# A product of two tiles goes from VectorE to GpSimd, and two out-projections change places, at the end of a causal mix with two FFNs

## The chip, the cores and the metric

One Trainium2 chip, one NeuronCore. The metric is the device time of one execution in microseconds (us). The kernel is written by hand in engine queues with semaphores: each engine runs its own program in order, and every hand-over is a semaphore count that one engine raises and another waits for.

## The reference

```python
# x: (2, 4096, 192), weight_gen: (2, 4096, 8, 7)
x = attn(x, weight_gen)           # softmax over 7 taps, causal mix of 7 rows; then 8192 tokens x 192
h = x @ w_in1                     # 192 x 2048
x = (h * (1 / (1 + exp(-h)))) @ w_out1            # FFN1, 2048 x 192
h = x @ w_in2                     # FFN2
P = a[0] + a[1]*h + a[2]*h**2 + a[3]*h**3
Q = 1 + abs(b[0])*abs(h) + abs(b[1])*h**2
out = (P / (Q + 1e-6)) @ w_out2
```

## The kernel before

The 8192 tokens are cut in 16 blocks (`NB`) of 512 tokens. In each block each FFN is done in 8 steps (`STEPS`), and a step is 256 of the 2048 hidden features: an in-projection (`in1`, `in2`) fills a hidden tile of 128 x 1024 in PSUM (`h1`, `h2`; in some steps `y2` is lent for it), the gate is computed on it, and an out-projection (`out1`, `out2`) adds the gated step to an output tile (`y1`, `y2`). An out-projection of one step is 16 matmul records in the trace, an in-projection 10.

The FFN2 gate of one step, as the engines share it:

- ScalarE: `square` (L490, the square of h, tile `sq`), `slope` (L500, the linear term, tile `num`), `scaled_abs` (L507, tile `den`), later `root` (L515) and `root_squared` (L520), which give a first estimate of 1/Q in `inv`. `estimate` is root, then root_squared.
- VectorE: `numerator_start` (L637, num = num * sq), `numerator_end` (L645, num = h * a + num), `denominator` (L654, den = sq * b + den), then `refine_start` (L661), `refine_end` (L666) and `divide` (L673), which improve the estimate and make the gated step for the out-projection.
- TensorE: in2 of a step waits until numerator_end has read the hidden tile that it overwrites; out2 waits for divide.
- GpSimd does four small set-up instructions at the start (L297 to L301) and nothing afterwards.

The buffers of a gate: `num` and `den` have four slots, `sq` and `inv` two. So `square` of step n waits until `denominator` and `numerator_start` of step n-2 have read their slot.

`body(b)` is one turn of the main loop: FFN1 of block b beside FFN2 of block b-1, whose out-projections run `LAG` = 4 steps behind. The turn of the last block, `body(15)`, differs: its FFN2 is that of block 14 (`late`), and of that block it runs no out-projection. The gated steps of block 14 are kept in a big tile (`late_g`), and the hidden tiles of its steps 4 and 6 lie in `y2`.

`alone(15)` is the last phase. There is no FFN1 left in it but the last out-projection of it. TensorE makes the FFN1 output of block 15 into the input of FFN2: two copies to `y1s` on ScalarE (L586, L587), transposes (L317, L319), `split_hi` on ScalarE (L474, L476), `split_lo` on VectorE (L617, L621). Then come the eight steps of FFN2 of block 15, with the held-back out-projections of block 14 set among them by an order that is written out by hand on each of TensorE, ScalarE and VectorE. Below, the steps of block 14 are called E0 to E7 and those of block 15 F0 to F7. The last step, F7, is refined and divided in halves (L823 to L829). At the end ScalarE copies the output and SyncE stores it.

Of the kernel before, what the change touches and what calls it, by code (L numbers as in the profile page):

```python
# [5 lines left out]
def causal_mix_then_two_ffn_kernel(  # L6
# [20 lines left out]
    ALU = mybir.AluOpType  # L27
# [11 lines left out]
    NB = TPP // J  # L39
# [6 lines left out]
    LAG = 4  # L46
# [9 lines left out]
    with ctx:  # L56
# [6 lines left out]
        def sem(name):  # L63
            return ctx.enter_context(nc.semaphore(name))
# [70 lines left out]
        s_lin = sem("s_lin")  # L135
        s_abs = sem("s_abs")
        s_m1 = sem("s_m1")
        s_num = sem("s_num")
        s_den = sem("s_den")
        s_root = sem("s_root")  # L140
# [11 lines left out]
        def when(eng, s, value):  # L152

            if not isinstance(value, int) or value > 0:
                eng.wait_ge(s, value)
# [23 lines left out]
        def only2(b):  # L179

            return isinstance(b, int) and b == NB - 1

        def late(b):


            return isinstance(b, int) and b == NB - 2

        def borrows_y2(b, i):

# [105 lines left out]
        @block.gpsimd  # L295
        def _(pool):
            pool.memset(xc[:, 0:HALO * D], 0.0).then_inc(s_zero, 1)  # L297
            pool.memset(q0col[:, :], Q0).then_inc(s_const, 1)
            pool.memset(ident[:, :], 0.0).then_inc(s_ident, 1)
            pool.wait_ge(s_ident, 1)  # L300
            pool.affine_select(out=ident[:, :], in_=ident[:, :], compare_op=ALU.not_equal, fill=1.0,  # L301
                               base=0, pattern=[[-1, P]], channel_multiplier=1).then_inc(s_ident, 1)

        XLOADS = 1 + BATCH

# [5 lines left out]
        def _(pe):  # L311
# [62 lines left out]
            def out1(b, i):  # L374
                pe.wait_ge(s_silu, b * STEPS + i + 1)
                if i == 0:
                    when(pe, s_x2_lo, b * 3)
                    when(pe, s_x2_hi, b * 3)
                out_proj(0, y1, g1[:, i % 2, :], i, s_out1)

            def transpose_x2(b):
                pe.wait_ge(s_y1s, b * 2 + 2)
                transpose_in(y1s, y1, s_t2)

            def in2(b, i):
                if only1(b) and i == 0:
                    pe.wait_ge(s_silu, STEPS)
                    pe.wait_ge(s_win_hi, 4)
                    pe.wait_ge(s_win_lo, 2 * len(WIN_CUTS[0]) + 2 * len(WIN_CUTS[1]))
                if only2(b) and i == 0:  # L390
                    pe.wait_ge(s_silu, NB * STEPS)
                elif late(b) and i == LAG:
                    pe.wait_ge(s_y2s, b)
                elif only2(b) or borrows_y2(b, i) or borrows_y2(b, i - 1):
                    when(pe, s_num, b * STEPS + i - 1)
                else:
                    when(pe, s_num, b * STEPS + i)
                in_proj(1, hidden2(b, i), i, s_in2, (s_x2_hi, s_x2_lo, b) if i == 0 else None)

            def out2(b, i):  # L400
                pe.wait_ge(s_g2, b * STEPS + i + 1)
                if i == 0 and only2(b):
                    pe.wait_ge(s_x2_lo, NB * 3)
                    pe.wait_ge(s_x2_hi, NB * 3)
                elif i == 0:
                    when(pe, s_y2s, b)
                if i == 0 and (only1(b) or late(b)):
                    pe.wait_ge(s_num, LAG if only1(b) else b * STEPS + STEPS - 1)
                out_proj(1, result(b)[0], gate2(b, i), i, s_out2_late if late(b) else s_out2,
                         NB * STEPS + 1 if only2(b) and i == STEPS - 1 else None)  # L410
# [25 lines left out]
            def alone(b):  # L436

                out1(b, STEPS - 1)
                transpose_x2(b)
                in2(b, 0)  # L440
                out2(b - 1, 0)
                out2(b - 1, 1)
                in2(b, 1)
                out2(b - 1, 2)
                in2(b, 2)
                for i in range(3, STEPS):
                    in2(b, i)
                    if i < STEPS - 1:
                        out2(b - 1, i)
                    out2(b, i - LAG_ALONE)  # L450
                out2(b, STEPS - 3)
                out2(b - 1, STEPS - 1)
                out2(b, STEPS - 2)
                out2(b, STEPS - 1)

            pe.wait_ge(s_ident, 2)
            transpose_x1(0)
# [12 lines left out]
        def _(act):  # L470
# [13 lines left out]
            def square(b, i):  # L484

                n = b * STEPS + i
                act.wait_ge(s_in2, n + 1)
                when(act, s_den, n - 1)
                when(act, s_m1, n - 1)
                nc.scalar.activation(sq[:, i % 2, :], flat(hidden2(b, i)), ACT.Square).then_inc(s_sq, 1)  # L490

            def slope(b, i):
# [86 lines left out]
            def alone(b):  # L579


                estimate([(b - 1, STEPS - 3)])

                act.wait_ge(s_out1, (b + 1) * STEPS)
                y = y1[:, :, 0:2 * D].rearrange("p c (q d) -> p c q d", d=D)
                nc.scalar.activation(heads(y1s[:, :, :]), y[:, :, :, 0:P], ACT.Copy).then_inc(s_y1s, 1)  # L586
                nc.scalar.activation(tails(y1s[:, :, :]), y[:, :, :, P:D], ACT.Copy).then_inc(s_y1s, 1)  # L587
                root(b - 1, STEPS - 2)
                split_hi(y1, xa_hi[1], xb_hl[1], b, s_t2, s_x2_hi)
                root_squared(b - 1, STEPS - 2)  # L590
                before = (b - 1, STEPS - 1)
                square(*before)
                scaled_abs(*before)
                slope(*before)
                for i in range(STEPS):
                    square(b, i)
                    scaled_abs(b, i)
                    slope(b, i)
                    if i == 0:
                        estimate([before])  # L600
                    estimate([(b, i)])
                drain_y2(b - 1)
                drain_y2(b)
# [10 lines left out]
        def _(dve):  # L614
# [16 lines left out]
            def numerator_start(b, i):  # L631

                n = b * STEPS + i
                u = num[:, i % 4, :]
                dve.wait_ge(s_sq, n + 1)
                dve.wait_ge(s_lin, n + 1)
                nc.vector.tensor_tensor(u, u, sq[:, i % 2, :], ALU.mult).then_inc(s_m1, 1)  # L637

            def numerator_end(b, i):

                n = b * STEPS + i
                u = num[:, i % 4, :]
                dve.wait_ge(s_m1, n + 1)
                dve.wait_ge(s_abs, n + 1)
                nc.vector.scalar_tensor_tensor(u, flat(hidden2(b, i)), aneg[:, 1:2], u, ALU.mult, ALU.add)\  # L645
                    .then_inc(s_num, 1)
# [147 lines left out]

            def alone(b):

                left, before = (b - 1, STEPS - 3), (b - 1, STEPS - 2)
                refine_start(*left)
                refine_end(*left)
                divide(*left)  # L800
                split_lo(y1, xa_hi[1], xa_lo[1], xb_hl[1], b, s_x2_hi, s_x2_lo)
                refine_start(*before)
                refine_end(*before)
                divide(*before)
                before = (b - 1, STEPS - 1)
                denominator(*before)
                numerator_start(*before)
                numerator_end(*before)
                for i in range(STEPS):
                    denominator(b, i)  # L810
                    refine_start(*before)
                    numerator_start(b, i)
                    refine_end(*before)
                    numerator_end(b, i)
                    divide(*before)
                    before = (b, i)

                n, i = NB * STEPS, STEPS - 1
                half = [slice(q * NT, (q + 1) * NT) for q in range(2)]
                u, v, w = num[:, i % 4, :], den[:, i % 4, :], inv[:, i % 2, :]  # L820
                dve.wait_ge(s_inv, n)
                for c in half:
                    nc.vector.scalar_tensor_tensor(v[:, c], v[:, c], Q0, w[:, c], ALU.add, ALU.mult).then_inc(s_t, 1)  # L823
                for q, c in enumerate(half):
                    dve.wait_ge(s_t, n + q)
                    nc.vector.scalar_tensor_tensor(v[:, c], v[:, c], 2.0, w[:, c], ALU.subtract, ALU.mult).then_inc(s_r, 1)
                for q, c in enumerate(half):
                    dve.wait_ge(s_r, n + q)
                    nc.vector.scalar_tensor_tensor(u[:, c], u[:, c], aneg[:, 0:1], v[:, c], ALU.add, ALU.mult)\  # L829
                        .then_inc(s_g2, 1)  # L830
# [36 lines left out]
```

## Time and profile before

| | us |
|---|---|
| time, median of 3 runs | 1328.1 |
| lowest and highest run | 1325.59, 1333.26 |
| profiled execution, span from its first to its last instruction | 1327.3 |
| PE (TensorE) busy in the span | 1284.5 (97%) |
| DVE (VectorE) busy | 1193.9 (90%) |
| ACT (ScalarE) busy | 1009.5 (76%) |
| POOL (GpSimd) busy | 1.7 (0%) |

The device time of the profiled execution itself is not listed apart from its span; the median of the runs lies 0.8 us above the span. PE is the matmul row, PEld the weight loads under it. Matmuls are pipelined and their ends are modelled, so that the share of PE says that it has work, not that it is at its peak. In the rows below, the times are us from the start of the span.

### The profile page before, as it was taken

How to read it: one execution, taken by the hardware profiler on the slowest of the kernel's cores; microseconds unless marked ns; L12 is line 12 of the kernel's file. 1: busy time of each engine (PE TensorE's matmuls, PEld its weight loads, DVE VectorE, ACT ScalarE, POOL GpSimd, SP SyncE). 2: the span in 40 equal slices, each digit the busy share in tenths (PEclk: the TensorE clock that was granted, in tenths of full speed). 3: DMA queues.
4: the chain of work that ended last, by engine and by line, in shares of the span. 5: the costliest groups of instructions: out<-in, count | busy, mean ns of one | idle time of the engine just before them, and what ended most of it. 6: DMA issues, size and time to landing. Idle time of an engine off the chain costs nothing.

```text
span 1327.3 us, 18041 instructions
## 1 busy us (share of the span) xinstructions
PE 1284.5 (97%) x6848; PEld 1170.4 (88%) x6848; DVE 1193.9 (90%) x1149; ACT 1009.5 (76%) x1012; POOL 1.7 (0%) x8
## 2 busy tenths in 40 slices
PE   2999999999999999999999999999999999999888
PEld 2888999999999999999999999999999999999777
DVE  6979898989989899898999989899898999987997
ACT  3467877877877877877877877877877877878975
POOL 0000000000000000000000000000000000000000
PEclk9999999999999999999999999999999999999989
DMA  9400000000000000000000000000000000000000
GB/s 255 106 6 4 28 12 30 12 30 0 12 30 12 30 0 12 30 12 30 12 30 0 12 30 12 30 0 13 28 12 30 12 30 0 12 0 13 1 0 24
DMA packets 10373, 31.46 MB, mean 24 GB/s; under 512 B 1013, under 2 KB 5491, under 8 KB 9713
## 3 DMA queue, kind: packets, MB, share of 16 engines
q1 hardware_dynamic: 10352, 31.19, 7.6%
q8 instruction: 13, 0.21, 0.1%
q14 instruction: 8, 0.06, 0.0%
HBM read 24.89 MB, written 6.29 MB: 23 GB/s over the span
## 4 chain that ended last, share of the span: by engine, by line
PE 92%; ACT 3%; DVE 2%; issue 1%; DMA 1%; SPq 0%; DVEq 0%; ACTq 0%
PE y L350 48%; PE h L339 42%; DMA num<-in_moe_w_in_dram 1%; DVE den L654 1%; PE y L317 1%; PE h L317 0%; ACT inv L515 0%; ACT L482 0%; DVE num L637 0%; ACT num L500 0%; PE y L339 0%; ACT g L482 0%; DVE den L661 0%; DVE num L645 0%; PE y L319 0%
## 5 line engine op out<-in xcount | busy, mean ns | idle before, releaser
L350 PE MATMUL y<-wout,g 128*128 128x192 f32 x2048 | 353.6, 326 | 1.5 <-ACT g L482 1.5
L350 PEld LDWEIGHTS y<-wout,g 128*128 128x128 f32 x2048 | 338.0, 190 | 10.7 <-ACT g L482 1.9
L350 PE MATMUL y<-wout,num 128*128 128x192 f32 x1920 | 331.7, 326 | 1.7 <-DVE num L673 1.5
L350 PEld LDWEIGHTS y<-wout,num 128*128 128x128 f32 x1920 | 315.2, 190 | 2.4 <-DVE num L673 1.8
L482 ACT ACTIVATE g<-h 128x1024 f32<-128x1024 f32 x128 | 131.4, 1027 | 168.1 <-PE h L339 161.7
L637 DVE TENSOR_TENSOR num<-num,sq 128x1024 f32<-128x1024 f32 x128 | 156.4, 1222 | 68.2 <-ACT num L500 68.2
L339 PE MATMUL h<-x_a_hi,win_a_hi 128*128 128x512 f32 x504 | 176.8, 432 | 11.1 <-DVE num L645 6.0
L490 ACT ACTIVATE sq<-h 128x1024 f32<-128x1024 f32 x124 | 126.7, 1022 | 66.5 <-PE h L339 66.0
L661 DVE SCALAR_TENSOR_TENSOR den<-den,inv 128x1024 f32<-128x1024 f32 x127 | 150.0, 1218 | 27.7 <-ACT inv L520 27.7
L654 DVE SCALAR_TENSOR_TENSOR den<-sq,babs,den 128x1024 f32<-128x1024 f32 x128 | 163.6, 1278 | 1.7 <-ACT den L507 1.2
L645 DVE SCALAR_TENSOR_TENSOR num<-h,aneg,num 128x1024 f32<-128x1024 f32 x124 | 158.9, 1282 | 3.0
L339 PE MATMUL h<-x_a_hi,win_a_lo 128*128 128x512 f32 x504 | 157.4, 394 | 0.0
L339 PE MATMUL h<-x_b_hl,win_b_hi 128*128 128x512 f32 x504 | 156.9, 393 | 0.3 <-DVE x_b_hl L621 0.3
L339 PE MATMUL h<-x_a_lo,win_a_hi 128*128 128x512 f32 x504 | 156.8, 392 | 0.0
L339 PE MATMUL h<-x_b_hl,win_b_lo 128*128 128x512 f32 x504 | 156.8, 392 | 0.0
L500 ACT ACTIVATE num<-h,aneg 128x1024 f32<-128x1024 f32 x124 | 149.1, 1203 | 1.6 <-PE y L350 1.6
L666 DVE SCALAR_TENSOR_TENSOR den<-den,inv 128x1024 f32<-128x1024 f32 x127 | 149.8, 1217 | 0.1
L515 ACT ACTIVATE inv<-den,q0col 128x1024 f32<-128x1024 f32 x128 | 141.2, 1146 | 8.9 <-DVE den L654 8.2
L673 DVE SCALAR_TENSOR_TENSOR num<-num,aneg,den 128x1024 f32<-128x1024 f32 x119 | 147.5, 1278 | 0.0
L507 ACT ACTIVATE den<-h,babs 128x1024 f32<-128x1024 f32 x124 | 138.6, 1117 | 0.0
L520 ACT ACTIVATE inv<-inv 128x1024 f32<-128x1024 f32 x128 | 128.2, 1045 | 0.3
L699 DVE TENSOR_TENSOR late_g<-late_g 128x768 f32<-128x768 f32 x112 | 104.3, 955 | 13.5 <-DMA late_g<-in_x_dram 5.7
(82 smaller groups left out, 1043.3 us busy)
## 6 DMA issues: line engine op xcount, KB each, us to landing
late_g<-in_x_dram SPq DMA_DIRECT2D x14, 960.0 KB
out_dram<-y2s SPq DMA_DIRECT2D x15, 384.0 KB, 2.3
wout<-in_moe_w_out_dram SPq DMA_DIRECT2D x2, 1536.0 KB, 22.7
late_g<-in_weight_gen_dram SPq DMA_DIRECT2D x1, 1568.0 KB, 23.5
num<-in_moe_w_in_dram SPq DMA_DIRECT2D x1, 1024.0 KB, 10.6
num<-in_moe_w_in_dram SPq DMA_DIRECT2D x2, 512.0 KB, 14.7
den<-in_moe_w_in_dram SPq DMA_DIRECT2D x1, 1024.0 KB, 11.9
den<-in_moe_w_in_dram SPq DMA_DIRECT2D x2, 512.0 KB, 17.4
```

The lines of the kernel that those rows point to most:

```text
L339: last = nc.tensor.matmul(h[:, q, :], w[:, f * P:(f + 1) * P], v[:, :], start=(c == 0), stop=(c == len(pairs) - 1))
L350: last = nc.tensor.matmul(y[:, j // 2, (j % 2) * D:(j % 2 + 1) * D], g[:, q * NT + j * P:q * NT + (j + 1) * P], wout[n][:, f, :], start=(f ...
L482: nc.scalar.activation(g1[:, i % 2, :], flat(hidden1(b, i)), ACT.Silu).then_inc(s_silu, 1)
L500: nc.scalar.activation(num[:, i % 4, :], flat(hidden2(b, i)), ACT.Identity, bias=aneg[:, 2:3], scale=aneg[:, 3:4]).then_inc(s_lin, 1)
L507: nc.scalar.activation(den[:, i % 4, :], flat(hidden2(b, i)), ACT.Abs, scale=babs[:, 0:1])\
L515: nc.scalar.activation(inv[:, i % 2, :], den[:, i % 4, :], ACT.Abs_reciprocal_sqrt, bias=q0col[:, :]).then_inc(s_root, 1)
L637: nc.vector.tensor_tensor(u, u, sq[:, i % 2, :], ALU.mult).then_inc(s_m1, 1)
L645: nc.vector.scalar_tensor_tensor(u, flat(hidden2(b, i)), aneg[:, 1:2], u, ALU.mult, ALU.add)\
L654: nc.vector.scalar_tensor_tensor(v, sq[:, i % 2, :], babs[:, 1:2], v, ALU.mult, ALU.add)\
L661: nc.vector.scalar_tensor_tensor(v, v, Q0, inv[:, i % 2, :], ALU.add, ALU.mult).then_inc(s_t, 1)
L666: nc.vector.scalar_tensor_tensor(v, v, 2.0, inv[:, i % 2, :], ALU.subtract, ALU.mult).then_inc(s_r, 1)
L673: nc.vector.scalar_tensor_tensor(gate2(b, i), num[:, i % 4, :], aneg[:, 0:1], den[:, i % 4, :], ALU.add, ALU.mult).then_inc(s_g2, 1)
```

## The change

GpSimd gets a loop of twelve `tensor_tensor` multiplications, for the steps E4 to E7 and F0 to F7, each waiting for `square` and `slope` of its step and raising a semaphore of its own, `s_m1_pool`. In these steps VectorE's numerator_start falls away, and numerator_end and `square` wait for GpSimd's count. In `alone`, TensorE's order puts the out-projection of E0 ahead of the transposes and that of E1 behind them, ahead of in2 of F0, and regroups the rest. ScalarE does square and slope of E7 ahead of split_hi and its scaled_abs behind it, the estimate of E6 after that, and in the steps of F slope ahead of scaled_abs. VectorE does split_lo right after finishing E5, then numerator_end and denominator of E7, then finishes E6; in the steps of F it does denominator, numerator_end, and then the three instructions of the step before in a row.

```diff
+        POOL_FROM = (NB - 2) * STEPS + LAG
+        def pooled(b, i):
+            return late(b) and i >= LAG or only2(b)
+        def cubed(eng, b, i):
+            n = b * STEPS + i
+            if pooled(b, i):
+                eng.wait_ge(s_m1_pool, n - POOL_FROM + 1)
+            else:
+                eng.wait_ge(s_m1, n + 1)
...
+            pool.wait_ge(s_const, 1)
+            for n in range(POOL_FROM, NB * STEPS):
+                when(pool, s_m1_pool, n - POOL_FROM)
+                pool.wait_ge(s_sq, n + 1)
+                pool.wait_ge(s_lin, n + 1)
+                u = num[:, n % 4, :]
+                pool.tensor_tensor(u, u, sq[:, n % 2, :], ALU.mult).then_inc(s_m1_pool, 1)
...
             def alone(b):                       # TensorE
                 out1(b, STEPS - 1)
+                out2(b - 1, 0)
                 transpose_x2(b)
-                in2(b, 0)
-                out2(b - 1, 0)
                 out2(b - 1, 1)
-                in2(b, 1)
-                out2(b - 1, 2)
-                in2(b, 2)
-                for i in range(3, STEPS):
+                for i in range(STEPS):
                     in2(b, i)
-                    if i < STEPS - 1:
-                        out2(b - 1, i)
-                    out2(b, i - LAG_ALONE)
-                out2(b, STEPS - 3)
-                out2(b - 1, STEPS - 1)
-                out2(b, STEPS - 2)
-                out2(b, STEPS - 1)
+                    if i < LAG_ALONE:
+                        out2(b - 1, i + 2)
+                    else:
+                        out2(b, i - LAG_ALONE)
+                        if i + 2 < STEPS:
+                            out2(b - 1, i + 2)
+                for i in range(STEPS - LAG_ALONE, STEPS):
+                    out2(b, i)
...
             def square(b, i):                   # ScalarE
-                when(act, s_m1, n - 1)
+                if pooled(b, i - 2) or only2(b):
+                    act.wait_ge(s_m1_pool, n - 1 - POOL_FROM)
+                else:
+                    when(act, s_m1, n - 1)
...
             def alone(b):                       # ScalarE
+                before = (b - 1, STEPS - 1)
                 estimate([(b - 1, STEPS - 3)])
                 ...
-                root(b - 1, STEPS - 2)
+                square(*before)
+                slope(*before)
                 split_hi(y1, xa_hi[1], xb_hl[1], b, s_t2, s_x2_hi)
-                root_squared(b - 1, STEPS - 2)
-                before = (b - 1, STEPS - 1)
-                square(*before)
                 scaled_abs(*before)
-                slope(*before)
+                estimate([(b - 1, STEPS - 2)])
                 for i in range(STEPS):
                     square(b, i)
+                    slope(b, i)
                     scaled_abs(b, i)
-                    slope(b, i)
...
             def numerator_start(b, i):          # VectorE
+                if pooled(b, i):
+                    return
             def numerator_end(b, i):
-                dve.wait_ge(s_m1, n + 1)
+                cubed(dve, b, i)
...
             def alone(b):                       # VectorE
-                left, before = (b - 1, STEPS - 3), (b - 1, STEPS - 2)
-                refine_start(*left)
-                refine_end(*left)
-                divide(*left)
+                def finish(step):
+                    refine_start(*step)
+                    refine_end(*step)
+                    divide(*step)
+                before = (b - 1, STEPS - 1)
+                finish((b - 1, STEPS - 3))
                 split_lo(y1, xa_hi[1], xa_lo[1], xb_hl[1], b, s_x2_hi, s_x2_lo)
-                refine_start(*before)
-                refine_end(*before)
-                divide(*before)
-                before = (b - 1, STEPS - 1)
+                numerator_end(*before)
                 denominator(*before)
-                numerator_start(*before)
-                numerator_end(*before)
+                finish((b - 1, STEPS - 2))
                 for i in range(STEPS):
                     denominator(b, i)
-                    refine_start(*before)
-                    numerator_start(b, i)
-                    refine_end(*before)
                     numerator_end(b, i)
-                    divide(*before)
+                    finish(before)
                     before = (b, i)
```

## Rows read from the trace of the kernel before

**Rows 1.** The page, part 1: busy time and share of each engine.
```profile
PE 1284.5 (97%) x6848; PEld 1170.4 (88%) x6848; DVE 1193.9 (90%) x1149; ACT 1009.5 (76%) x1012; POOL 1.7 (0%) x8
```
**Rows 2.** Stretches: length, busy us (instructions) of PE, PEld, DVE, ACT, POOL; clock; DMA.
```profile
1268.60:1273.04 4.44, 0.04 (x2) 0.00 (x1) 4.44 (x5) 4.41 (x5) 0.00 (x0) 0.93 0.00 0
1273.04:1278.30 5.26, 5.26 (x13) 4.29 (x14) 5.26 (x5) 3.42 (x4) 0.00 (x0) 0.50 0.01 3
1283.40:1308.40 25.00, 25.00 (x139) 23.39 (x139) 24.19 (x22) 17.21 (x17) 0.00 (x0) 1.00 0.00 1
```
**Rows 3.** Waits of PE from 1224 us: total us, times, longest.
```profile
PE h L339 <- DVE num L645: 6.0, 3, 4.4
```
**Rows 4.** Chain that ended last: start us, us, what.
```profile
1183.17 0.44 PE y L317 x4
1183.60 0.22 PE y L319 x2
...
1245.49 2.61 PE y L350 x16
...
1273.04 4.63 PE h L339 x10
...
1298.67 2.28 PE h L339 x10
```
**Rows 5.** Timeline of DVE: start us, us, line, operation, tiles, count.
```profile
1239.06 1.28 DVE L645 SCALAR_TENSOR_TENSOR num<-h,aneg,num 128x1024 f32<-128x1024 f32 x1
...
1247.40 1.22 DVE L661 SCALAR_TENSOR_TENSOR den<-den,inv 128x1024 f32<-128x1024 f32 x1
1248.66 1.22 DVE L666 SCALAR_TENSOR_TENSOR den<-den,inv 128x1024 f32<-128x1024 f32 x1
1249.92 1.28 DVE L673 SCALAR_TENSOR_TENSOR late_g<-num,aneg,den 128x1024 f32<-128x1024 f32 x1
...
1260.12 1.27 DVE L654 SCALAR_TENSOR_TENSOR den<-sq,babs,den 128x1024 f32<-128x1024 f32 x1
...
1262.44 1.22 DVE L637 TENSOR_TENSOR num<-num,sq 128x1024 f32<-128x1024 f32 x1
...
1267.10 1.28 DVE L654 SCALAR_TENSOR_TENSOR den<-sq,babs,den 128x1024 f32<-128x1024 f32 x1
...
1310.60 1.28 DVE L654 SCALAR_TENSOR_TENSOR den<-sq,babs,den 128x1024 f32<-128x1024 f32 x1 [0.41 <-ACT den L507]
...
1316.40 1.27 DVE L673 SCALAR_TENSOR_TENSOR num<-num,aneg,den 128x1024 f32<-128x1024 f32 x1
```
**Rows 6.** Timeline of ACT, same columns.
```profile
1225.74 1.20 ACT L500 ACTIVATE num<-y,aneg 128x1024 f32<-128x1024 f32 x1
1226.83 1.12 ACT L507 ACTIVATE den<-y,babs 128x1024 f32<-128x1024 f32 x1
...
1268.42 1.15 ACT L515 ACTIVATE inv<-den,q0col 128x1024 f32<-128x1024 f32 x1 [1.73 <-DVE den L654]
1269.60 1.06 ACT L520 ACTIVATE inv<-inv 128x1024 f32<-128x1024 f32 x1
1270.56 1.00 ACT L490 ACTIVATE sq<-h 128x1024 f32<-128x1024 f32 x1
1271.46 1.10 ACT L507 ACTIVATE den<-h,babs 128x1024 f32<-128x1024 f32 x1
...
1309.39 1.11 ACT L507 ACTIVATE den<-h,babs 128x1024 f32<-128x1024 f32 x1
```
**Rows 7.** Timeline of POOL: two of its eight instructions, the second its last.
```profile
0.74 1.06 POOL L297 MEMSET late_g<- 128x1152 f32 x1 [0.29 <-POOLq L856]
...
2.20 0.29 POOL L301 TENSOR_SCALAR_AFFINE_SELECT ident<-ident 128x128 f32<-128x128 f32 x1 [0.23 <-POOL ident L299]
```
**Rows 8.** Timeline of DVE: its first instruction.
```profile
2.84 0.39 DVE L727 TENSOR_REDUCE tap_stat<-late_g 128x32 f32<-128x224 f32 x1 [2.84 <-DMA late_g<-in_weight_gen_dram]
```
**Rows 9.** Timeline of PE: start of in2 of E7.
```profile
1242.91 0.76 PE L339 MATMUL h<-x_a_hi,win_a_hi 128*128 128x512 f32 x2
```

More of the change, by code:

```diff
@@ L137, in causal_mix_then_two_ffn_kernel @@
         s_m1 = sem("s_m1")
+        s_m1_pool = sem("s_m1_pool")
         s_num = sem("s_num")
```

## The prediction

> **What bounds the kernel now.** I read the page first, then a table of stretches, the waits of PE, the chain that ended last, and last the timelines of the last phase. The page says that PE has work for 97% of the span [rows 1], so that nothing outside its stalls can be won. The change touches only what comes after about 1224 us, so the whole question is what PE loses there. The waits say it: three waits of in2 for numerator_end, 6.0 us together, of which one alone is 4.4 [rows 3]. The stretches show the place. From 1268.60 to 1273.04 PE is idle while DVE is busy for all 4.44 us; in the 5.26 us behind it PE works at a granted clock of 0.50, the 1.2 GHz level; from 1283.40 to 1308.40 PE is busy for all of 25.00 us at 1.00 [rows 2]. So the last phase has three parts: first VectorE's gates set the pace, then PE, then VectorE again when PE has run out of held-back work.
>
> How fast the gates go is the distance between two denominators: F0's starts at 1260.12, F1's at 1267.10 [rows 5], so 6.98 us for a step, and VectorE has no gap in it: six full-size instructions and the moved product. From 1283 on a step is one in2 and two out-projections, 2.28 + 2 x 2.61 = 7.50 us of PE [rows 4]. From F0's denominator to F7's (1310.60) it is 50.48 us [rows 5].
>
> **The change part by part.**
>
> The product leaves VectorE: twelve instructions of 1.22 us [rows 5], 14.6 us in all. That is not the gain, because another loop stands close behind. Per step of F the loop of ScalarE and VectorE in the new order is, from start to start: root to root_squared 1.18, root_squared to square 0.96, square to the next 0.90 (1268.42, 1269.60, 1270.56, 1271.46), slope to scaled_abs 1.09 (1225.74 to 1226.83), scaled_abs to the denominator 1.21 (1309.39 to 1310.60), denominator to root 1.32 (1267.10 to 1268.42) [rows 5, 6]. The sum is 6.66 us. Before, slope lay outside this loop, behind scaled_abs; the new order puts its 1.09 us into it. VectorE alone would need two starts of about 1.2 us, then the three instructions of the step before, which wait for one another: 1.26 + 1.26 + 1.28 = 3.80 (1247.40, 1248.66, 1249.92) [rows 5], 6.2 us in all. So ScalarE's loop decides, and a step falls from 6.98 to 6.66 only, as long as PE and GpSimd allow it.
>
> GpSimd's price. The trace has no such instruction. From below: a memset of 1152 elements a partition takes 1.06 us and reads nothing, which for 1024 is 0.94. From above: affine_select reads and writes 128 elements in 0.29 [rows 7], by length 2.3 us for 1024, and twice that, 4.6, if a second operand has to be fetched as slowly as the first. I take 2.3, the row that reads, computes and writes. The Trainium skill, GPSIMD Engine Reference, 3.1 Elementwise, gives 4497 ns for a tensor_tensor of 2048 fp32; half of it is an estimate of 2.25, and the sum would be the same.
>
> Where 2.3 is hidden: GpSimd starts when slope ends, which is 1.21 + 1.09 - 1.20 = 1.1 us ahead of the denominator's start, and numerator_end can't start before the denominator is through, 1.28 behind its start. So some 2.4 us less a hand-over cost nothing. What exceeds this makes numerator_end and the finish of the step before late, and in turn the next denominator, but only over two steps: slope's end to the next but one denominator is the product, one numerator_end and one finish (p + 0.1 + 1.2 + 3.8); added to the 5.56 from denominator to the next slope's end it must not exceed 2 x 6.66 = 13.3. That holds up to p = 2.7. At p = 4.6 a step would be 7.6.
>
> In the turn of block 15's FFN1 (E4 to E6) the product is off VectorE but later. In an even turn numerator_end comes first in VectorE's order and now waits for GpSimd: for E5 until slope's end plus 2.3, some 1.1 us later than at 1239.06 [rows 5]. What stands behind it is the denominator and two divides; what waits for it is in2 of E7, which began at 1242.91 [rows 9], when that numerator_end would end at about 1241.5. This is hidden, with a cover of 1.4 us. I set the turn at zero, and each step of it costs what GpSimd goes over that cover.
>
> The order around the transposes. The last out1 ends at 1245.49 + 2.61 = 1248.10. Then come out2 of E0 (2.61), transposes (0.44 + 0.22), out2 of E1 (2.61), in2 of F0 (2.28) [rows 4]: in2 ends at 1256.3. Square, slope, scaled_abs follow, and F0's denominator can start 0.90 + 1.09 + 1.21 = 3.2 later, at 1259.5 (up to 0.4 more if VectorE is still on E6), against 1260.12: a gain of 0.3. PE does two out-projections while it would have waited for the copies and for split_hi; ScalarE's split_hi waits for transposes that come 2.6 later, with scaled_abs of E7 and the estimate of E6 behind it, and this is why the earlier PE work doesn't bring the gates forward more. No DMA is moved, and no queue of SP's; GpSimd's queue holds nothing else.
>
> After F7's denominator: numerator_end, then refine_start and refine_end of F6, 1.28 + 1.28 + 1.26 + 1.26 = 5.1 from its start to F6's divide, where it was 1316.40 - 1310.60 = 5.8 [rows 5]: 0.7 won. From that divide to the end nothing changes: 10.9 us of the span.
>
> What comes back: with seven steps at 6.66 (46.6 us) PE runs out of held-back out-projections at about 1303 and has gaps of 3 to 4 us ahead of out2 of F5 and F6. A gap of 4.4 was followed by the lower level, at which an in2 took 4.63 instead of 2.28 [rows 4]. The two halves of the last out-projection, 1.3 each, could cost up to 2.6 more; where the clock holds, nothing. I take 1.5.
>
> The sum: -0.3 (start) - 3.9 (50.48 to 46.6) - 0.7 (F7) + 1.5 (clock) = -3.4 us. The profiled execution had a span of 1327.3; 1323.9 with that, and with the 0.8 by which the median stands above the span 1324.7. I say 1325, which is 0.2% less. Without the clock's share it is 1323.
>
> **The rivals.**
>
> *VectorE and GpSimd hold each other up.* Both would fetch from the same memory at the same time. Denominator, refine_start, refine_end and divide read two tiles there, numerator_end one beside a PSUM tile. The trace can't say what this costs: GpSimd's last instruction ends at 2.49, VectorE's first starts at 2.84 [rows 7, 8], so that no row has both at work. The bounds are nothing, as in my sum, and one after the other for the whole length. In the latter, a step is 1.2 + 1.2 + 3.8 + 2.3 = 8.5: the finish of the step before is on VectorE when GpSimd asks, GpSimd goes next, the denominator waits behind it, and root waits for the denominator. Seven steps are then 59.5 instead of 50.48, +9.0; on the way to F0 the products of E4, E6, E7 and F0 push by 1.0, 1.3, 2 and 2, some +6.5; -0.7 and +1.5 as above. That is 1327.3 + 16.3 + 0.8 = 1344. It decides the sign: from 1325 to 1334.7, the bound of slower, is 9.7 us over twelve products, 0.8 us each. Nothing in the rows speaks for or against; the order helps it, because GpSimd's work falls between divide and denominator, both with two tiles; so it gets nearly the forecast's chance. The Trainium skill, SBUF — State Buffer, Who interferes with whom, says just this: an instruction of VectorE with two inputs in SBUF contends with one of GpSimd that reads SBUF, through an interface that both share, and the later one waits for the whole of the other. By that rule the time is near 1344; no run here shows it yet. If the delay is only a stretch of 0.3 to 0.8 us for each product, the time is 1328 to 1334.
>
> *GpSimd is slower than its cover.* At 4.6 us a step is 7.6 instead of 6.66, 7 x 0.9 = 6.6 more: 1331. For it speaks the second operand, against it that no row comes near.
>
> *The product was the bound after all and more is won.* If the clock holds at the end and the loop is shorter than its parts (slope behind square may go in 0.9, as square does), 7 x 0.2 + 1.5 less: 1322; only the edge of faster.
>
> **How the numbers follow.** A measurement of this kernel tells a change of about 0.5% (6.6 us) from none, so faster is below 1321.5 and slower above 1334.7. Forecast, no or little contention, 1325: 0.40, with 1321 to 1329 as its own range. Contention in part, 1328 to 1334: 0.10. In full or nearly, 1335 to 1344: 0.37. Slow GpSimd, 1331: 0.05. More won, 1319 to 1322: 0.08. Faster: most of the last, and a little of the forecast, 0.09; slower 0.37, with 0.01 of slow GpSimd 0.38; same 0.53. The range takes in both ends, 1320 to 1344; what lies outside is the edge of the last case and a contention that also slows PE's start.
>
> **What would show it.** Twelve products on POOL of about 2.3 us; denominators of F0 to F7 6.7 us apart with ScalarE without gaps between root and scaled_abs; F0's denominator near 1259.5; gaps of PE only behind 1303. Wrong would be: denominators 7.5 to 8.5 apart, with VectorE's instructions of 1.2 us stretched to 2 or 3, or gaps ahead of them that GpSimd releases; products of over 2.7 us; or a wait of out2 of E0 at 1248, which needs numerator_end of E6.

## The result, and the profile after

The changed kernel takes 1344.45 us (median of 4 runs, 1341.76 to 1344.7) against 1328.37 before (4 runs too): a ratio of 1.0113, 95% interval 1.0077 to 1.0149. It is slower by some 15 us, where no change was forecast (1325, range 1320 to 1344).

Part 1 of its page, beside [rows 1]:

```profile
PE 1290.0 (96%) x6848; PEld 1175.0 (87%) x6848; DVE 1198.4 (89%) x1137; ACT 1009.9 (75%) x1012; POOL 33.8 (3%) x20
```

VectorE has twelve instructions fewer and is busy 4.5 us *longer*. That is the first sign: the 14.6 us that left it have come back inside other instructions. The timeline of VectorE in one step, F2 (start, us, line, operation), to read against [rows 5]:

```profile
1280.92 1.28 DVE L695 SCALAR_TENSOR_TENSOR num<-num,aneg,den 128x1024 f32<-128x1024 f32 x1
1282.70 2.80 DVE L676 SCALAR_TENSOR_TENSOR den<-sq,babs,den 128x1024 f32<-128x1024 f32 x1 [0.50 <-ACT den L529]
1285.42 1.27 DVE L667 SCALAR_TENSOR_TENSOR num<-h,aneg,num 128x1024 f32<-128x1024 f32 x1
1286.62 1.21 DVE L683 SCALAR_TENSOR_TENSOR den<-den,inv 128x1024 f32<-128x1024 f32 x1
1287.86 1.23 DVE L688 SCALAR_TENSOR_TENSOR den<-den,inv 128x1024 f32<-128x1024 f32 x1
1289.12 1.28 DVE L695 SCALAR_TENSOR_TENSOR num<-num,aneg,den 128x1024 f32<-128x1024 f32 x1
1290.90 2.80 DVE L676 SCALAR_TENSOR_TENSOR den<-sq,babs,den 128x1024 f32<-128x1024 f32 x1 [0.50 <-ACT den L529]
```

and that of GpSimd, with one product for which VectorE happened to stand idle (the first):

```profile
1241.68 2.37 POOL L324 TENSOR_TENSOR num<-num,sq 128x1024 f32<-128x1024 f32 x1 [8.69 <-ACT num L522]
...
1281.74 2.67 POOL L324 TENSOR_TENSOR num<-num,sq 128x1024 f32<-128x1024 f32 x1 [5.53 <-ACT num L522]
1289.95 2.67 POOL L324 TENSOR_TENSOR num<-num,sq 128x1024 f32<-128x1024 f32 x1 [5.53 <-ACT num L522]
```

The denominator, 1.28 before, is 2.79 or 2.80 long in every step of F but F0. Put its end beside the product's: the product ends at 1281.74 + 2.67 = 1284.41, the denominator at 1285.50, 1.09 later, a little less than one undisturbed run of it (1.28). The product in turn asked while the divide was still running (1280.92 to 1282.20) and is 0.30 longer than alone. The row names a wait of 0.50 for ScalarE ahead of the denominator, but none for GpSimd; the row of a held instruction is simply long. Two waits of other engines show what it costs (total us, times, longest), and behind them stands one row of the first, the root of F2:

```profile
ACT inv L537 <- DVE den L676: 23.1, 9, 2.9
...
PE y L372 <- DVE num L695: 11.6, 6, 5.3
```
```profile
1285.53 1.15 ACT L537 ACTIVATE inv<-den,q0col 128x1024 f32<-128x1024 f32 x1 [2.95 <-DVE den L676]
```

ScalarE's root now waits some 2.9 us for the denominator in each step from F1 on. The loop of the prediction, 6.66, with the 1.32 from denominator to root replaced by 1285.53 - 1282.70 = 2.83, is 8.17 us; the rows show 1290.90 - 1282.70 = 8.20.

To place the loss, the profiles are best compared from the square of E4 on, the first instruction that the change can reach. The code ahead of it is the same, yet this square begins 3.0 us later here (and between 1219.98 and 1229.96 in all the profiles below; why it scatters stays open). Before, and then after:

```profile
1224.82 1.02 ACT L490 ACTIVATE sq<-y 128x1024 f32<-128x1024 f32 x1 [1.24 <-PE y L339]
```
```profile
1227.82 1.02 ACT L512 ACTIVATE sq<-y 128x1024 f32<-128x1024 f32 x1 [1.24 <-PE y L361]
```

From there to the end of the span it was 1327.3 - 1224.82 = 102.5 and is 1342.9 - 1227.82 = 115.1: 12.6 longer. Of these, 4.7 lie ahead of F0's denominator (35.3 to 40.0; it starts at 1267.83), 5.4 between the denominators of F0 and F7 (50.5 to 55.9; F7's starts at 1323.69), 2.5 behind it (16.7 to 19.2).

In the first of the three, 2.0 is the divide of E6, just ahead of F0's denominator. F0's product asked 0.23 before it, and the divide is 3.31 long instead of 1.28 (VectorE, GpSimd):

```profile
1264.59 3.31 DVE L695 SCALAR_TENSOR_TENSOR late_g<-num,aneg,den 128x1024 f32<-128x1024 f32 x1
```
```profile
1264.36 2.46 POOL L324 TENSOR_TENSOR num<-num,sq 128x1024 f32<-128x1024 f32 x1 [4.96 <-ACT num L522]
```

Another 2.4 come in the turn of block 15: ScalarE's first copy to `y1s` starts 25.7 behind the square of E4 where it was 23.3. E4's denominator, held to 3.03, makes ScalarE late; TensorE's gap before its next in-projection grows from 1.20 to 2.02, the granted clock from 1240.6 to 1244.4 is then 0.55, and twenty matmul records of the two in-projections there take 6.29 where they took 4.71 at a clock of 1.00.

In the last of the three, 0.6 is F7's own denominator, held like the others (F6's divide starts 6.4 behind it instead of 5.8). The other 1.9 are TensorE, which comes to its last out-projections out of gaps of 5.33 and 3.95 us. Before, and then after:

```profile
1317.73 2.87 PE L350 MATMUL y<-wout,num 128*128 128x192 f32 x16 [1.50 <-DVE num L673]
1320.81 2.87 PE L350 MATMUL y<-wout,num 128*128 128x192 f32 x16 [0.20 <-DVE num L829]
```
```profile
1323.26 4.25 PE L372 MATMUL y<-wout,num 128*128 128x192 f32 x16 [5.33 <-DVE num L695]
1331.45 7.85 PE L372 MATMUL y<-wout,num 128*128 128x192 f32 x32 [3.95 <-DVE num L695]
```

In the stretch from 1331.4 to the end the granted clock is 0.79; it was 0.99 from 1317.7 to the end before.

### The profile page after: what moved, and what is told of

It is laid out like the page before. It is cut to its first block, busy times and chain, and to the rows that moved or that the text cites. A ratio compares the mean times of both kernels' runs of the same rounds, so it can differ in the third digit from the quotient of the medians.

```text
span 1342.9 us, 18041 instructions
## 1 busy us (share of the span) xinstructions
PE 1290.0 (96%) x6848; PEld 1175.0 (87%) x6848; DVE 1198.4 (89%) x1137; ACT 1009.9 (75%) x1012; POOL 33.8 (3%) x20
## 3 DMA queue, kind: packets, MB, share of 16 engines
HBM read 24.89 MB, written 6.29 MB: 23 GB/s over the span
## 4 chain that ended last, share of the span: by engine, by line
PE 87%; DVE 5%; ACT 4%; issue 2%; DMA 1%; SPq 0%; DVEq 0%; ACTq 0%
PE y L372 45%; PE h L361 40%; DVE den L676 2%; DMA late_g<-in_x_dram 1%; ACT inv L537 1%; ACT den L529 1%; DVE late_g L721 1%; ACT sq L512 1%; ACT num L522 1%; PE y L339 1%; PE h L339 0%; DVE late_g L729 0%; ACT L501 0%; PE y L361 0%; ACT g L501 0%
## 5 line engine op out<-in xcount | busy, mean ns | idle before, releaser
L372 PE MATMUL y<-wout,num 128*128 128x192 f32 x1920 | 335.8, 329 | 11.6 <-DVE num L695 11.6
L372 PEld LDWEIGHTS y<-wout,num 128*128 128x128 f32 x1920 | 318.7, 192 | 14.2 <-DVE num L695 14.0
L659 DVE TENSOR_TENSOR num<-num,sq 128x1024 f32<-128x1024 f32 x116 | 141.9, 1224 | 67.3 <-ACT num L522 67.3
L676 DVE SCALAR_TENSOR_TENSOR den<-sq,babs,den 128x1024 f32<-128x1024 f32 x128 | 177.7, 1388 | 4.6 <-ACT den L529 4.1
```

Of the source, the lines that this page charges most:

```text
L372: last = nc.tensor.matmul(y[:, j // 2, (j % 2) * D:(j % 2 + 1) * D], g[:, q * NT + j * P:q * NT + (j + 1) * P], wout[n][:, f, :], start=(f ...
L676: nc.vector.scalar_tensor_tensor(v, sq[:, i % 2, :], babs[:, 1:2], v, ALU.mult, ALU.add)\
```

## The experiments

"Step" is the mean distance from F0's numerator_end to F7's, over seven (in e7 to e10, of the second instruction that makes the numerator there); "tail" is from the square of E4 to the end of the span, of one profile each; the ratio is to the kernel before, with its 95% interval. The kernel before was timed again beside each group: its median was 1325.70 for e1 to e4, 1325.97 for e5 to e8 and 1327.23 for e9 to e11, so that times of different groups are to be compared by their ratios.

| kernel | step | tail | ratio |
|---|---|---|---|
| before | 7.21 | 102.5 | 1 |
| changed | 8.20 | 115.1 | 1.0113 (1.0077 to 1.0149) |
| e1 product on VectorE, new orders | 6.99 | 104.0 | 1.0019 (0.9991 to 1.0046) |
| e2 product on GpSimd, old orders | 8.06 | 113.3 | 1.0121 (1.0081 to 1.0161) |
| e3 GpSimd only writes | 6.72 | 99.2 | 0.9976 (0.9956 to 0.9997) |
| e4 denominator reads PSUM | 7.50 | 109.5 | 1.0073 (1.0054 to 1.0093) |
| e5 scaled_abs ahead of slope | 8.29 | 116.1 | 1.0102 (1.0059 to 1.0146) |
| e6 two copies on GpSimd | 7.75 | 108.8 | 1.0036 (1.0015 to 1.0057) |
| e7 sum on GpSimd beside PSUM reads | 6.69 | 99.0 | 0.9969 (0.9951 to 0.9987) |
| e8 the same, out-projections held | 6.34 | 96.6 | 0.9953 (0.9932 to 0.9975) |
| e9 as e8, sum not gated | 7.30 | 106.8 | 1.0034 (1.0009 to 1.0059) |
| e10 as e8, sum on VectorE | 7.35 | 104.8 | 1.0021 (0.9996 to 1.0046) |
| e11 as e1, out-projections held | 6.99 | 102.5 | 0.9999 (0.9973 to 1.0024) |

The theory behind them: a GpSimd instruction that reads SBUF and a VectorE instruction with two operands in SBUF can't run at the same time; whichever comes later waits for the whole of the other. The rivals: the new orders cost the time; GpSimd's product is only late; GpSimd's work disturbs VectorE whatever either reads; the two collide on a tile that both read (`sq`).

**e1 and e2: the orders, or the product?** In e1 the loop on GpSimd goes and VectorE's last phase has the product again, between refine_start and refine_end as before:

```diff
             return late(b) and i >= LAG or only2(b)      # pooled
+            return False
...
                     denominator(b, i)
-                    numerator_end(b, i)
-                    finish(before)
+                    refine_start(*before)
+                    numerator_start(b, i)
+                    refine_end(*before)
+                    numerator_end(b, i)
+                    divide(*before)
```

> All new orders of TensorE, ScalarE and VectorE stay, GpSimd does nothing, the twelve products are VectorE instructions again. If the hold-up between VectorE and GpSimd is the cause: denominators of F0 to F7 about 7.0 us apart, none longer than 1.3 us, time 1325 to 1329. If the new orders are the cause (slope ahead of scaled_abs, split_hi behind two more out-projections): steps of over 7.5 us and a time of 1336 or more.

e2 is the reverse: the kernel before with only GpSimd's loop, `s_m1_pool` and the waits for it.

> The orders of before on every engine, and only the twelve products on GpSimd. Hold-up: VectorE and GpSimd one after the other, 8.2 to 8.6 us a step in F, time 1338 to 1346. New orders to blame: the products alone are a gain, 1322 to 1326.

e1 came out at 1328.05, with steps of 6.99; e2 at 1341.72. The product's place alone makes the loss, the orders alone none. In e2 scaled_abs comes ahead of slope, so that the denominators of F are undisturbed, and the step is still 8.06, a little under the 8.2 to 8.6 expected: refine_start or the divide is held instead (3.22 to 3.41, once beside each product of F1 to F7). Where GpSimd comes first, the denominator shows it in e2 too. The rows are VectorE's denominator of E7 and its refine_start during the product of F1, then GpSimd's products of F0 and F1:

```profile
1257.91 3.38 DVE L681 SCALAR_TENSOR_TENSOR den<-sq,babs,den 128x1024 f32<-128x1024 f32 x1
...
1269.69 3.38 DVE L688 SCALAR_TENSOR_TENSOR den<-den,inv 128x1024 f32<-128x1024 f32 x1
```
```profile
1257.64 2.57 POOL L324 TENSOR_TENSOR num<-num,sq 128x1024 f32<-128x1024 f32 x1 [2.04 <-ACT num L525]
1269.26 2.73 POOL L324 TENSOR_TENSOR num<-num,sq 128x1024 f32<-128x1024 f32 x1 [9.06 <-ACT num L525]
```

The second pair answers the last rival: refine_start reads `den` and `inv`, the product `num` and `sq`, so that no tile is common to them, and refine_start is held all the same, to 1.08 behind the product's end.

**e3: GpSimd busy for as long, but without reading.**

```diff
-                pool.tensor_tensor(u, u, sq[:, n % 2, :], ALU.mult).then_inc(s_m1_pool, 1)
+                pool.memset(fill[:, :], 0.5)             # a tile of 1536 elements
+                pool.memset(u, 0.5).then_inc(s_m1_pool, 1)
```

> As the changed kernel, but each product is replaced by two memsets of 1536 and 1024 elements, about 2.4 us together, which wait for the same semaphores and read nothing (the product is left out). If VectorE is held by GpSimd's reading: denominators 1.28 us long, steps of 6.7 us, about 1325, the sum of the forecast. If it is held by any work of GpSimd, or if the late numerator_end is the cause: 8.2 us a step and 1340 to 1345 as in the changed kernel.

VectorE and GpSimd at F4:

```profile
1289.40 1.29 DVE L678 SCALAR_TENSOR_TENSOR den<-sq,babs,den 128x1024 f32<-128x1024 f32 x1 [0.36 <-ACT den L531]
```
```profile
1288.43 1.39 POOL L325 MEMSET fill<- 128x1536 f32 x1 [4.42 <-ACT num L524]
1289.75 0.96 POOL L326 MEMSET num<- 128x1024 f32 x1
```

The denominator runs in the middle of GpSimd's 2.28 us and keeps its 1.29. The denominators of F2 to F7 are 6.69 apart, the tail is 3.3 shorter than before, and the time is 1322.87 beside 1325.70 for the kernel before (0.9976; times the forecast's 1328 that is 1325). All waits, orders and semaphores are those of the changed kernel: neither GpSimd's being busy nor the lateness of numerator_end costs it its time. From this tail to the changed kernel's it is 15.9 us, 1.3 us for each product.

**e4: the same product, but the denominator with one operand in PSUM.**

```diff
+                first = flat(hidden2(b, i)) if only2(b) else sq[:, i % 2, :]
-                nc.vector.scalar_tensor_tensor(v, sq[:, i % 2, :], babs[:, 1:2], v, ALU.mult, ALU.add)\
+                nc.vector.scalar_tensor_tensor(v, first, babs[:, 1:2], v, ALU.mult, ALU.add)\
```

> As the changed kernel, but the denominator of F0 to F7 takes its first operand from the hidden tile in PSUM instead of the square in SBUF (the square is left out of it); same instruction, same length, same waits. If two operands in SBUF are what holds it: denominators of F 1.28 us long in the middle of the products, 6.7 to 7.0 us a step, time 1331 to 1335, since the delays ahead of F0 stay. If it is held by the product whatever it reads: 2.8 us, 8.2 us a step, 1344.

VectorE and GpSimd; the first line of each is from F1, the second shows the product of F3 and the divide of F1:

```profile
1269.29 1.28 DVE L677 SCALAR_TENSOR_TENSOR den<-h,babs,den 128x1024 f32<-128x1024 f32 x1 [0.49 <-ACT den L529]
...
1282.02 3.29 DVE L696 SCALAR_TENSOR_TENSOR num<-num,aneg,den 128x1024 f32<-128x1024 f32 x1
```
```profile
1268.35 2.68 POOL L324 TENSOR_TENSOR num<-num,sq 128x1024 f32<-128x1024 f32 x1 [8.04 <-ACT num L522]
...
1281.70 2.53 POOL L324 TENSOR_TENSOR num<-num,sq 128x1024 f32<-128x1024 f32 x1 [3.43 <-ACT num L522]
```

All eight denominators of F are 1.27 or 1.28, that of F1 in the middle of a product (it ends at 1271.03). The time, 1334.06, is in the range expected, though only because the kernel before was faster in this group (the ratio, 1.0073, times 1328 would be 1338); the step, 7.50, is not (6.7 to 7.0 was). Two distances between denominators are 6.7, the third 9.3: there GpSimd asks just ahead of the divide, two operands in SBUF, and that is 3.29 long. The hold-up changes to the next instruction that can be held.

**e5: let the denominator go first.**

```diff
                     square(b, i)
-                    slope(b, i)
                     scaled_abs(b, i)
+                    slope(b, i)
```

> As the changed kernel, but in the steps of F ScalarE does scaled_abs ahead of slope, so that the denominator can start about 1.1 us before GpSimd may. Hold-up by turns: the denominators become 1.28 us long, but the product is then held by them and holds the next two-operand instruction in its turn, so that a step is still 8.2 us or more on average and the time 1338 to 1346. If slope's place in ScalarE's loop were the cause, a step would fall to 7 us or less and the time to 1330 or less.

Measured 1340.41, step 8.29. The denominators are 1.28 long, and the divide is held in every other step (VectorE, GpSimd):

```profile
1277.29 3.25 DVE L695 SCALAR_TENSOR_TENSOR num<-num,aneg,den 128x1024 f32<-128x1024 f32 x1
```
```profile
1276.78 2.68 POOL L324 TENSOR_TENSOR num<-num,sq 128x1024 f32<-128x1024 f32 x1 [3.23 <-ACT num L522]
```

So the place of slope in ScalarE's loop, which the prediction charged, isn't what sets the step here.

**e6: one operand read at a time.**

```diff
-                pool.tensor_tensor(u, u, sq[:, n % 2, :], ALU.mult).then_inc(s_m1_pool, 1)
+                pool.tensor_copy(fill[:, :], sq[:, n % 2, :])      # a tile of 1024 elements
+                pool.tensor_copy(u, sq[:, n % 2, :]).then_inc(s_m1_pool, 1)
```

> As the changed kernel, but each product is two copies of the square on GpSimd, one operand read by each (the product is left out), about 2 us together by the memset of 0.95 us for 1024. If reading as such is what blocks: denominators held until a copy has ended, 1.5 to 2.5 us long, a time between that of the writes alone and that of the product, 1328 to 1342. If only the fetch of two operands blocks: denominators of 1.28 us and about 1325.

VectorE and GpSimd at F1:

```profile
1274.32 1.48 DVE L678 SCALAR_TENSOR_TENSOR den<-sq,babs,den 128x1024 f32<-128x1024 f32 x1 [0.49 <-ACT den L531]
```
```profile
1273.35 1.37 POOL L325 COPY fill<-sq 128x1024 f32<-128x1024 f32 x1 [5.51 <-ACT num L524]
1274.67 2.03 POOL L326 COPY num<-sq 128x1024 f32<-128x1024 f32 x1
```

This is the taking of turns in three rows. The first copy ends at 1274.72; the denominator, which began at 1274.32, ends 1.08 after that, at 1275.80; the second copy began at 1274.67 and ends 0.90 after the denominator, at 1276.70. Reading one operand holds as much as reading two, only for a shorter time. The time, 1.0036 times before or about 1333, lies between that of e3 and of the changed kernel.

**e7 to e10: a version that keeps the two apart.** If only reads collide, GpSimd may work while VectorE has one operand in PSUM. In e7 the numerator of F is made by two such instructions, each of which multiplies by the hidden tile in PSUM (Horner's form: ScalarE's linear term times h, then plus a factor and times h again), and GpSimd gets the sum in the denominator instead of the product. For that a and b are divided by b[1] beforehand (`fcol`), and the sum has no factor left. GpSimd's loop runs over the steps of F, and its gate is the line with `s_g2`:

```diff
+                pool.wait_ge(s_g2, n - 1)                # the divide of two steps before is through
...
+                pool.tensor_tensor(v, v, sq[:, n % 2, :], ALU.add).then_inc(s_den, 1)
...
+                    nc.vector.tensor_tensor(u, h, u, ALU.mult).then_inc(s_m1, 1)
...
+                    nc.vector.scalar_tensor_tensor(u, u, fcol[:, 1:2], h, ALU.add, ALU.mult).then_inc(s_num, 1)
+                    finish(before)
...
+                        square(b, i + 1)                 # ScalarE, ahead of the estimate of i
+                        scaled_abs(b, i + 1)
```

> New orders, products of E on VectorE. In F0 to F7 the numerator is made in Horner's form, by two VectorE instructions that read the hidden tile in PSUM and one tile in SBUF, and GpSimd makes the sum of square and absolute value (a and b are divided by b[1] once, so that the sum needs no factor); GpSimd starts when the divide of two steps before is through, that is beside the two Horner instructions, and ScalarE does square and scaled_abs of the next step ahead of the estimate. If only two operands in SBUF conflict: VectorE 6.2 to 6.7 us a step, GpSimd's sum 2.4 to 2.7, time 1321 to 1326, 0.2 to 0.5% below before. If any VectorE instruction conflicts with GpSimd: 8 us a step, above 1335.

e8 is e7 with two held-back out-projections put off on TensorE, so that E6's comes with in2 of F5 and E7's between the out-projections of F5 and F6.

> As the run before, with TensorE's out-projections of E6 and E7 put off: E6 beside F2 of the out-projections two steps later, E7 between those of F5 and F6, so that TensorE is idle for shorter at the end. If the lower clock of the last out-projections costs what the forecast took, 1 to 2 us less than the run before; if not, the same.

VectorE and GpSimd in e8, at F2:

```profile
1278.48 1.22 DVE L848 TENSOR_TENSOR num<-h,num 128x1024 f32<-128x1024 f32 x1
1279.73 1.28 DVE L852 SCALAR_TENSOR_TENSOR num<-num,fcol,h 128x1024 f32<-128x1024 f32 x1
1280.93 1.28 DVE L689 SCALAR_TENSOR_TENSOR den<-den,fcol,inv 128x1024 f32<-128x1024 f32 x1
```
```profile
1278.73 2.37 POOL L325 TENSOR_TENSOR den<-den,sq 128x1024 f32<-128x1024 f32 x1 [3.87 <-DVE num L702]
```

The sum lasts 2.37, as long as GpSimd's product alone, and lies beside the two instructions that read PSUM, which keep 1.22 and 1.28; it ends 0.09 behind them. Six of the seven steps of e8 are 6.20 to 6.23. e7 gives 1322.86, a ratio of 0.9969, and e8 1321.21, 0.9953: both faster than before beyond their intervals, e8 by 5.9 us of tail. Two steps of e7 are 7.48, the pace of TensorE with two out-projections a step; e8 spreads these. The difference of e7 and e8 is within their intervals; the tails differ by 2.4.

> As the kernel with the held order, but GpSimd's sum starts as soon as square and scaled_abs are there, which is beside refine_start, refine_end or divide (two operands in SBUF each) and not beside the Horner instructions. If the conflict depends on what VectorE reads at that moment: one of these three instructions about 3 us long in each step, 7.5 to 8.6 us a step, 1330 to 1342. If the gain of the gated kernel came from Horner's form and not from where the sum lies: 6.2 us a step, 1321.

e9 is e8 without the gate (the line with `s_g2`). Where the sum falls beside refine_start, that is held (VectorE, GpSimd):

```profile
1296.22 3.04 DVE L688 SCALAR_TENSOR_TENSOR den<-den,fcol,inv 128x1024 f32<-128x1024 f32 x1
```
```profile
1295.81 2.36 POOL L324 TENSOR_TENSOR den<-den,sq 128x1024 f32<-128x1024 f32 x1 [2.17 <-ACT den L529]
```

The step was 7.30 (7.5 to 8.6 was expected) and the ratio 1.0034. That the step is shorter than expected comes from this: in three of the seven steps the sum happens to cost little (6.2 to 6.4); but the same instructions make the kernel slower than before or faster by where GpSimd's one lies.

> As the kernel with the held order, but the sum is a VectorE instruction again, so that VectorE has six full-size instructions a step. Expected: 6.23 + 1.2 = 7.4 us a step, time 1327 to 1333. If the sum on GpSimd were no help: 1321, as with it.

e10, with the sum as a VectorE instruction, has steps of 7.35 and a ratio of 1.0021: Horner's form and the orders are no gain by themselves, GpSimd's sum in the right place is.

**e11: what the end costs.** e1 with the out-projections of e8.

> New orders and the product on VectorE as in the first experiment, with the out-projections of E6 and E7 put off. Steps of 6.99 us as there; if the lower clock of the last two out-projections was what made its end 2 us longer, the time from the square of E4 to the end is about 102 us instead of 104, which is that of the kernel before; if not, 104.

In e1 the last 32 matmul records stand for 8.11 us behind a gap of 4.12, in e11 for 5.36:

```profile
1312.59 8.11 PE L365 MATMUL y<-wout,num 128*128 128x192 f32 x32 [4.12 <-DVE num L685]
```
```profile
1317.06 5.36 PE L365 MATMUL y<-wout,num 128*128 128x192 f32 x32
```

e11 runs its stretch from 1309 to 1314 at 0.50 granted, with the out-projection of F5 in it, and is at the higher level again (1.00 from 1317 on) for the last two. The tail falls from 104.0 to 102.5, near the 102 expected; the ratio, 0.9999, cannot tell the two apart. In e1 the last two out-projections ran at 0.68 (1312.5 to 1321).

## Why the prediction was wrong

- **The step that failed** is the term for VectorE and GpSimd holding each other up, which the sum took at nothing, the lower of its two bounds. No row of the kernel before had both engines at work, so the rows gave no ground for nothing or for full serialization; the chip shows nearly the latter. From e3, in which GpSimd writes for about as long and reads nothing, to the changed kernel the tail grows by 15.9 us, 1.3 for each product. The other parts of GpSimd's price were right: the length (2.3 taken, 2.37 alone), and the cover, as far as e3's 2.3 us of writes show it (steps of 6.69). (The Trainium skill, GPSIMD Engine Reference, 3.1 Elementwise, had led to an estimate of 2.25, 0.12 too little.)
- e3 shows the rest of the sum, term by term against the tail before: 0.2 won ahead of F0's denominator (0.3 forecast), 3.6 from there to F7's (3.9), 0.8 to F6's divide (0.7), and 1.2 lost from there to the end (1.5, the clock term); 3.3 shorter in all where 3.4 was forecast. The loop of ScalarE (6.66) was right with it, and VectorE's finish of three (3.80; in the rows of F2 above 1286.62 to 1290.40).
- The rival that named the hold-up gave 1344, and 1344.45 was measured. Its parts were less exact. It had a step of 8.5 where 8.20 was measured: 8.17 is ScalarE's loop with the held denominator in it, and VectorE and GpSimd are not quite serial. It had 6.5 ahead of F0 where it was 4.7, and 16.3 in all where the tail shows 12.6. That it hit the time so closely is luck: the 3.0 by which the square of E4 happened to come later made up for most of the difference.
- The Trainium skill, SBUF — State Buffer, Who interferes with whom, has the rule of that rival, and every part of it that was tried agrees: two SBUF inputs against a GpSimd read block (2.80 for 1.28), one SBUF input doesn't (1.28 in e4, 1.22 in e8), a GpSimd write doesn't (1.29 in e3), and the later one waits to the end of the other (e6). It was given too small a chance.
- The turn of block 15 was set at zero, because the delay of in2 of E7 was covered. The hold-ups in it cost 2.4 by another way: E4's denominator, ScalarE, and a lower clock of TensorE.
- The orders around the transposes gain as little as forecast (0.2 in e3). In e1, where VectorE still makes the products, they gain nothing: F0's denominator is 36.2 behind the square of E4, where it was 35.3. The forecast's clock term of 1.5 was of the right kind: 1.2 in e3, 1.9 in the changed kernel, and in e1 the end is 2.1 longer than before (1324.3 - 1305.46 = 18.8 from F7's denominator to the end, against 16.7); with e11's order of out-projections it is 17.4.
- One reading of the rows was a slip without effect: a step of VectorE before had six full-size instructions with the moved product among them, not six and the product.

## What to carry to other kernels

Work on GpSimd that reads SBUF relieves VectorE only where VectorE reads at most one tile from SBUF meanwhile: look at what VectorE does in the very microseconds in which GpSimd will run, not at the shares of busy time. If it reads two, both take turns, and in the changed kernel VectorE lost 1.5 to 2.0 us at each held instruction (2.80 and 3.31 for 1.28) to save 1.2. Then let GpSimd wait, by a semaphore, for the instructions that read PSUM, or leave the work where it was. And where no row can price a term, a bound of nothing is no better founded than the other end.

## What the runs showed of the hardware

A held VectorE instruction shows in the trace as one long instruction (2.80, 3.04, 3.29 for some 1.25), with no idle time put down to GpSimd and no releaser that names it, so that neither the waits nor the busy share point at the engine that held it; its end, about 1.1 us behind the other's end, does. GpSimd's copy of 128x1024 takes 1.05 where nothing holds it (e6), its two-operand instruction 2.37:

```profile
1243.00 1.05 POOL L325 COPY fill<-sq 128x1024 f32<-128x1024 f32 x1 [7.24 <-ACT num L524]
```

The copy holds VectorE just as fully, to its end: what holds is that GpSimd reads, not how many operands it reads.
